# Order of the expert slots: all wide slots first, then all narrow ones

**Profile.** The page is one execution under the profiler, slowest core; times in us unless marked ns, Lnnn a source line. Parts: engine busy times, 40 slices in busy tenths (PEclk is TensorE's granted clock), DMA queues, the critical chain, the costliest instruction groups (busy, mean ns, idle before and its releaser), DMA issues.

```text
span 866.1 us, 21567 instructions
## 1 busy us (share of the span) xinstructions
PE 848.1 (98%) x9392; PEld 819.8 (95%) x9392; DVE 526.3 (61%) x1099; ACT 325.6 (38%) x569; POOL 276.1 (32%) x290
## 2 busy tenths in 40 slices
PE   6899999999999999999999999999999999999997
PEld 5699999999999999999999999999999999999997
DVE  6595828556447427518607507649777857767762
ACT  3452313323223213213303312255466746555732
POOL 2362424525305404504504402320242324233301
PEclk9799999999999999999999999999999999999999
DMA  9722212203103202202201000094577758666720
GB/s 332 278 75 104 67 47 75 84 11 102 48 2 94 74 1 84 83 1 76 62 33 39 2 1 28 23 417 150 195 271 269 299 195 310 241 267 242 312 89 23
DMA packets 24576, 110.53 MB, mean 128 GB/s; under 512 B 3528, under 2 KB 12380, under 8 KB 19618
## 3 DMA queue, kind: packets, MB, share of 16 engines
q1 hardware_dynamic: 20370, 98.12, 31.2%
q0 software_dynamic: 3968, 10.84, 3.3%
q10 hardware_dynamic: 144, 0.20, 0.1%
HBM read 99.69 MB, written 10.83 MB: 128 GB/s over the span
## 4 chain that ended last, share of the span: by engine, by line
PE 83%; DVE 1%; issue 0%; POOL 0%; ACT 0%; POOLq 0%
PE bank L539 29%; PE bank L576 15%; PE bank L1361 15%; PE bank L1318 12%; PE bank L1337 3%; PE bank L424 2%; PE bank L472 1%; PE bank L467 1%; PE bank L1298 1%; PE bank L432 1%; PE bank L453 1%; PE bank L1346 1%; PE bank L490 1%; PE bank L1284 0%; PE bank L1267 0%
## 5 line engine op out<-in xcount | busy, mean ns | idle before, releaser
L539 PE MATMUL bank<-xnt_hi,wgv_hi 128*128 128x384 f32 (+1 forms) x648 | 212.2, 327 | 0.3 <-DVE h L858 0.3
L539 PE MATMUL bank<-xnt_hi,wgv_lo 128*128 128x384 f32 (+1 forms) x648 | 206.1, 318 | 0.0
L539 PE MATMUL bank<-xnt_lo,wgv_hi 128*128 128x384 f32 (+1 forms) x648 | 205.9, 318 | 0.0
L945 POOL TENSOR_TENSOR hid_lo<-h,hid_hi 128x384 fp32r<-128x384 f32 (+1 forms) x108 | 103.7, 965 | 284.6 <-ACT hid_hi L659 284.6
L852 DVE TENSOR_TENSOR sig<-bank,sig 128x384 f32<-128x384 f32 (+1 forms) x108 | 54.7, 507 | 169.3 <-ACT sig L663 167.1
L539 PEld LDWEIGHTS bank<-xnt_hi,wgv_hi 128*128 128x128 f32 x648 | 122.9, 190 | 4.5 <-DVE xnt_lo L771 1.2
L539 PEld LDWEIGHTS bank<-xnt_lo,wgv_hi 128*128 128x128 f32 x648 | 123.0, 190 | 0.0
L539 PEld LDWEIGHTS bank<-xnt_hi,wgv_lo 128*128 128x128 f32 x648 | 122.8, 189 | 0.0
L1722 POOL DMA_INDIRECT out<-ey,row_token x31 | 41.9, 1353 | 207.0 <-DVE ey L1642 195.0
L663 ACT ACTIVATE sig<-bank 128x384 f32<-128x384 f32 (+1 forms) x108 | 49.2, 456 | 150.1 <-PE bank L539 149.9
L576 PE MATMUL bank<-wo_hi,hid_hi 128*128 128x400 f32 x288 | 99.7, 346 | 0.4 <-POOL hid_lo L945 0.3
(11 more groups left out here) (210 smaller groups left out, 1576.3 us busy)
## 6 DMA issues: line engine op xcount, KB each, us to landing
w_raw<-w SPq DMA_DIRECT2D x38, 1536.0 KB, 9.6
unit<-qka SPq DMA_DIRECT2D x22, 768.0 KB, 4.5
x_rows<-y SPq DMA_DIRECT2D x24, 192.5 KB, 3.2
vals<-v SPq DMA_DIRECT2D x24, 192.0 KB, 2.5
turned_too<-wo_turned SPq DMA_DIRECT2D x3, 576.0 KB, 12.1
landing<-wg SPq DMA_DIRECT2D x2, 768.0 KB, 7.8
landing<-wv SPq DMA_DIRECT2D x2, 768.0 KB, 6.8
land_d<-wo SPq DMA_DIRECT2D x2, 576.0 KB, 3.9
```

Of the source, the lines that this page charges most:

```text
L539: mm = pe.matmul(gv_bank(k)[w][:, cols], wp[:, w, k, kc, :], xp[:, h, kc, cols], start=(kc == 0 and n == 0), stop=(kc == KC - 1 and n == 2))
L945: pool.tensor_tensor(hidden(hid_lo, i)[:, k, cols], h32[:, k % 2, cols], hidden(hid_hi, i)[:, k, cols].bitcast(F32), ALU.subtract)\
```

**Starting point.**

| what | value |
|---|---|
| the profiled execution's own time, its span | 867.95 us, 866.1 us |
| TensorE matmul busy, whole span | 848.1 us (98%) |
| VectorE, ScalarE, GpSimd busy | 526.3, 325.6, 276.1 us |
| data moved, mean rate | 110.53 MB, 128 GB/s |
| data moved from 590 us to the end, mean rate | 60.87 MB, 221 GB/s |
| waits of ScalarE for w1 to land, from 590 us | 30.1 us, 14 times, longest 7.5 us |
| waits of TensorE in the slots | weight load for the low part of rows 0.3 us, once |
| the eight transposes of a narrow slot's hidden tile, weight-load row | 0.97 us |
| landing of a 1.5 MB load after its issue, median | 8.0 us |

**Computes.**

```python
# attention, per batch and head, 768 steps in time
state = alpha[:, :, t, :, None] * state + np.einsum('bhd,bhe->bhde', k[:, :, t], v[:, :, t])
y[:, :, t] = np.einsum('bhd,bhde->bhe', q[:, :, t], state)
# dense block
xn = x / rms * rms_g
x = (silu(xn @ w_gate) * (xn @ w_val)) @ w_out
# experts: D 384, F 1024
e_idx = np.argmax(x @ w_gate, axis=1)
for e in range(8):
    mask = e_idx == e
    h = np.maximum(x[mask] @ w1[e], 0.0)
    ye = h @ w2[e]
    out[mask] = gate_w[mask, None] * eom[mask, e, None] * ye
```

**Change tried.** The string that gives the kind of each slot in turn is another one. All loops, buffers and semaphore counts are worked out from it. The first three slots are wide in both, and the last one narrow.

```diff
-KINDS = "WWWNWNWWNWNWWNWNWWN"
+KINDS = "WWWWWWWWWWWWNNNNNNN"
```

**Effect.** About level: a run takes 0.42% more time than it did.

The kernel after takes 871.39 us (median of 16 runs), beside 867.87 us for the kernel before (16 runs): ratio 1.0042, 95% interval 1.0031 to 1.0053. It is slower by about 3.6 us (2.7 to 4.6).

What follows compares the result with a forecast made beforehand. The prediction took TensorE to bound the kernel in the slots, so the change could only add waits: 2.2 us at the end, 0.8 for narrow slots in a row, 0.2 for slot 3, together 3.2 us, giving 870.2 us, range 868.4 to 873.8.

Steps and rivals of the forecast that it cites:

- TensorE bounds the slots: In the slots TensorE waits for almost nothing and keeps the same work, 12 wide and 7 narrow slots; only waits can change.
- The wait at the end: Last slot's output product: TensorE stands still about 2.2 us while VectorE scales slot 17's output, then makes the hidden tile's low part.
- Narrow slots in a row: Late w1 loads leave about zero margin before the hidden tile's transposes, some four times; 0 to 0.6 us each, together 0.8 us.
- The pace of the DMA engines: If loads of neighbouring slots keep each other back, they set the narrow stretch's speed and the upper end, 873.8 us, is reached.
- Slot 3's second gathered tile: Slot 3 needs two gathered tiles instead of one when its transposes are due: 0 to 0.5 us, 0.2 in the total.
- The rival: End's wait partly hidden, loads land in time: only about 1 us added, 868.0 us, no change; chance of within 0.2%: 0.17.

**Why the prediction was right, and where its steps missed.**

**The outcome.** The prediction was 870.2 us, slower by 3.2 us; measured are 871.39 us, slower by about 3.6. The main cause is that the last two slots are both narrow. TensorE then stands still for 2.2 us (2.5 us on its weight loads) ahead of the last output product, until VectorE has made the low part of the last slot's hidden tile. With this ending alone in the otherwise mixed order the kernel took 871.78 us, ratio 1.0037, with the same wait. With the order after kept, and in the last but one iteration ScalarE's conversions of w2 put ahead of its relus and VectorE's low part of the hidden tile ahead of its scaling, the wait was gone and the kernel took 869.00 us, ratio 1.0008. (The kernel before took 868.84 and 868.78 us beside these two.) The rest, 0.9 us, is a wait for the gathered rows of slot 3.

**TensorE bounds the slots, and its work does not change: right.** Its busy time is 848.1 us before and 848.2 us after; waits could only be added.

**The wait at the end, 2.2 us: the size was right, the cause half right, and that it fitted so well was luck.** The prediction had the low part of the hidden tile wait behind the scaling of slot 17's output, which starts 0.3 us after that output's end: 0.3 + 0.62 + 1.28 = 2.2. That holder exists, but a second one ends at nearly the same time. VectorE first makes the low part of the last slot's w2 (3.43 us), and that starts late, at 855.95, because ScalarE's conversions of w2 stand in its order behind the relu of the last hidden tile. The prediction put this work at nothing, though the code of the kernel before has it ahead of the scaling. The step that failed is the 0.3 us between the output's end and the scaling, taken as the time to start. Where nothing else holds VectorE, the scaling starts 0.03 us after the last matmul's end (858.40 to 858.43, with only the conversions of w2 moved forward), and no run shows 0.3 us for that. In the kernel after it starts 0.3 us behind the end (858.97 to 859.29) because it follows the low part of w2 without a gap. The runs settle it. With the scaling moved behind the hidden tile's low part, the wait on the matmul row was still 1.7 us; with only the conversions of w2 moved forward it was 1.9 us; with both it was gone. In time the wait cost 2.5 us, as on the weight loads: with this ending alone the stretch of the slots grew by 2.5 us. The Trainium skill, page "PSUM — Partial Sum Buffer", section "Engine vs sequencer instructions", says that the queues of ScalarE and VectorE are strictly first in, first out. The traces agree: work ready at 858.3 stood until 859.82 behind two other jobs of the same engine.

**Narrow slots in a row, 0.8 us: this term was too large, it measured 0.** The prediction saw w1 usable 11.1 us after its issue and put 0 to 0.6 us on each of four slots. In the kernel after, w1 was usable 11.0 us after its issue for the first slot of the row and 9.8 to 10.3 us for the three behind it, and the two conversions and two relus took 3.8 us (813.88 to 817.71) where 4.2 were reckoned. The transposes were due at about 817.7. For the first slot of the row the margin was as near zero as foretold, 0.1 us, and it held; for the three behind it, it was 0.8 to 1.3 us. Narrow iterations came every 9.57 to 9.60 us. Five narrow slots in a row with a wide one behind them did bring a wait of 1.2 us, of another kind: by the trace VectorE, put back by a late load of w1, made the low part of the next rows too late. No run tested that cause.

**The pace of the DMA engines, named for the upper end of the range: not reached.** A narrow slot moves 3.15 MB of weights and 0.39 MB of rows in and out. Over 9.6 us that is 369 GB/s. The trace shows 362 GB/s over three iterations of the row (811.4 to 840.1 us), with the DMA engines busy for 96% of the time, and 410 GB/s in 5 us of them (825 to 830 us). So the pace was close, but TensorE never waited for it. The Trainium skill, page "DMA: Bandwidth & Descriptors", section "Where 436 GB/s comes from", states about 358 GB/s per core as the limit that binds between HBM and SBUF. By that figure the slot's bytes would take an estimated 9.9 us and TensorE would wait 0.3 us in each. The trace of this one core goes above it, by little over three iterations and clearly over 5 us, and TensorE has no such wait; the measurement decides.

**Slot 3's second gathered tile, 0 to 0.5 us: somewhat too small.** The wait of TensorE for it measured 0.6 us on the matmul row and 0.9 us on the weight loads. With slot 3 alone made wide, the wait was 0.4 and 0.7 us; the times, at ratio 0.9999 (0.9989 to 1.0008), don't resolve it.

**The sum.** Predicted were 2.2 + 0.8 + 0.2; the trace has 2.5 + 0.0 + 0.9 = 3.4 us on the weight loads. That one term too large and two too small nearly cancelled is luck. The rival, that the end's wait is partly hidden and only about 1 us is added, did not happen in the kernel after; with the orders of both engines changed it did (0.9 us over the stretch before).

**What to carry to other kernels.**

Where an order repeats, look at its last step first: in the middle of this list the next slot's hidden product covered such a wait, at the end nothing did. Before blaming one instruction for a late result, list all that its engine must finish ahead of it, and look whether it had idle time: two holders that end together give little when one is freed (here 0.3 or 0.5 us, and 2.5 us with both). And waits of one engine for its loads are no cost as long as its own margin to TensorE lasts; compare the time of arrival with the time when TensorE needs the result.

**What the runs showed of the hardware that was not expected.**

Within the row of narrow slots, a gather of 128 rows landed 6.0 to 8.8 us after its issue, beside 3.9 us (median of three, kernel before, 619 to 628 us) where no load of weights was under way. In the kernel after, slot 18's rows landed at 842.5 (issued at 836.50, 6.0 us), 1.6 us before their transposes. With so small a margin, one late gather (issued at 837.82, 7.0 us) showed up as a wait of TensorE of 0.9 us (1.4 us on the weight loads); that was in the kernel with only VectorE's scaling moved back. In that run the GpSimd instruction of the scatter ahead of the gather is recorded with 3.37 us, in the kernel after with 1.70 us. What made it longer wasn't tried. The narrow row ran at 410 GB/s over 5 us on this one core, and where the weights of the first three slots are loaded together (566 to 588 us of the kernel after) it moved 416 GB/s over 22 us.
